# Bonus products of the last two chunks on GpSimd, a bank for the last chunk's rows, and a first expert multiplied in two column halves

### What does this kernel compute?

```python
# B=2, H=8, S=768, DH=48, D=384, E=8, F=1024
for t in range(S):                                   # attention
    cur = einsum('bhd,bhe->bhde', u * k_t, v_t)
    y[t] = einsum('bhd,bhde->bhe', r_t, state + cur)
    state = w * state + einsum('bhd,bhe->bhde', k_t, v_t)
# experts: e is argmax(x @ w_gate), or the token before's expert where sigmoid(x @ w_local) >= 0.5
x = softmax(x @ w_gate)[e] * (relu(x @ w1[e]) @ w2[e])
# gated layer
h = relu(x @ w_in); u, v = h[..., :512], h[..., 512:]
out = (u * (w_spatial @ layer_norm(v) + b_spatial)) @ w_out
```

### What does the change do?

The products of values and bonus of chunks 10 and 11 move from ScalarE to GpSimd, two operations a chunk, and GpSimd's third split of weights comes after them. The last chunk's rows go to bank 0, which the scores no longer need, and not to bank 5; the last attend waits for no earlier rows and logits. The last chunk's bonus matmuls and its bonus copy come earlier, and the last two chunks' transposes come after the last attend. For the first expert the high products of f = 0, 2, 4 and 6 (before: 0 and 2) are done ahead of the low ones, each in two halves of 128 token columns; two filler matmuls ahead of them are gone.

```diff
--- before.py
+++ after.py
@@ -277,6 +277,7 @@
         s_bon = sem("s_bon")
         s_bonus = sem("s_bonus")
         s_vc = sem("s_vc")
+        s_vp = sem("s_vp")
         s_scores = sem("s_scores")
         s_U = sem("s_U")
         s_state = sem("s_state")
@@ -299,6 +300,7 @@
         s_hot = sem("s_hot")
         s_count = sem("s_count")
         s_total = sem("s_total")
+        s_upto = sem("s_upto")
         s_marked = sem("s_marked")
         s_spread = sem("s_spread")
         s_iota = sem("s_iota")
@@ -448,7 +450,7 @@
 
         def y_bank_of(n):
 
-            return bank[4 + n % 2]
+            return bank[4 + n % 2] if n < NC - 1 else bank[0]
 
         tab_r = bank[7][:, :].rearrange("p (m t) -> p m t", m=NP)
 
@@ -614,8 +616,23 @@
                     nc.gpsimd.memset(carried[:, 0:1], 0.0)
                     chain.link(nc.gpsimd.memset(carry[:, :, :], 1.0))
                     nc.gpsimd.memset(carry[:, :, 0:1], 0.0).then_inc(s_const, 1)
-                if n in (5, 7, 9):
+                if n in (5, 7):
                     make_low(pool, (n - 5) // 2)
+
+
+            for n in (NC - 2, NC - 1):
+                q = n % 2
+                if q == 0:
+                    pool.wait_ge(s_slot_v[(n // 2) % 2], 16 * (n // 4 + 1))
+                pool.wait_ge(s_bonus, n + 1)
+                for g in range(2):
+                    done = nc.gpsimd.tensor_tensor(
+                        X[:, n, :].rearrange("p (m g e) -> p m g e", m=NP, g=2)[:, :, g, :],
+                        vN[:, (n // 2) % 2, q, :, 2 * g * DH:(2 * g + 1) * DH],
+                        bonus[:, q * H:(q + 1) * H].rearrange("p (m g a) -> p m g a", m=NP, a=1)[:, :, g, :]
+                        .to_broadcast([P, NP, DH]), ALU.mult)
+                done.then_inc(s_vp, 1)
+            make_low(pool, 2)
 
             def gather_x(e):
                 for t in range(2):
@@ -728,8 +745,11 @@
 
             def rows_of(n):
                 dve.wait_ge(s_y, n + 1)
-                dve.wait_ge(s_vc, n + 1)
-                nc.vector.tensor_tensor(X[:, n, :], bank[4 + n % 2][:, 0:D], X[:, n, :], ALU.add).then_inc(s_X, 1)
+                if n < NC - 2:
+                    dve.wait_ge(s_vc, n + 1)
+                else:
+                    dve.wait_ge(s_vp, n - (NC - 3))
+                nc.vector.tensor_tensor(X[:, n, :], y_bank_of(n)[:, 0:D], X[:, n, :], ALU.add).then_inc(s_X, 1)
 
             def bonus_of(n):
                 q = n % 2
@@ -743,11 +763,14 @@
             dve.wait_ge(s_const, 2)
             for n in range(NC):
                 mask(n)
+                if n == NC - 1:
+                    bonus_of(n)
                 if n:
                     rows_of(n - 1)
                 if (n + 1) % NCB:
                     hand_on(n)
-                bonus_of(n)
+                if n < NC - 1:
+                    bonus_of(n)
                 if n + 2 < NC:
                     decay(n + 2)
             rows_of(NC - 1)
@@ -805,7 +828,7 @@
             dve.wait_ge(s_total, 1)
             nc.vector.tensor_tensor_scan(upto[:, :, :].rearrange("p e c -> p (e c)"),
                                          carry[:, :, :].rearrange("p e c -> p (e c)"), bank[3][:, 0:E * NC], 0.0,
-                                         ALU.mult, ALU.add)
+                                         ALU.mult, ALU.add).then_inc(s_upto, 1)
 
             nc.vector.memset(eps[:, :], 1e-6).then_inc(s_eps, 1)
 
@@ -1057,7 +1080,8 @@
             act.wait_ge(s_tabT, 1)
             nc.scalar.activation(tab_kN[:, :, :].rearrange("p h e -> p (h e)"), bank[5][:, :], ACT.Copy).then_inc(s_tabN, 1)
             for n in range(NC):
-                values_by_bonus(n)
+                if n < NC - 2:
+                    values_by_bonus(n)
                 if n:
                     rowsT_of(n - 1)
                 if (n + 1) % NCB:
@@ -1239,7 +1263,7 @@
                 p, q = divmod(n, 2)
                 pe.wait_ge(s_slot_v[p % 2], 16 * (p // 2 + 1))
                 pe.wait_ge(s_mask, n + 1)
-                if n >= 2:
+                if 2 <= n < NC - 1:
                     pe.wait_ge(s_X, n - 1)
                     pe.wait_ge(s_logit, n - 1)
                 if n % NCB:
@@ -1280,16 +1304,20 @@
             for n in range(NC):
                 if n + 1 < NC:
                     scores_of(n + 1)
-                if n:
+                if 0 < n < NC - 1:
                     rows_transposed(n - 1)
+                if n == NC - 2:
+                    bonus_matmuls(n + 1)
                 attend(n)
-                if n + 1 < NC:
+                if n == NC - 1:
+                    for late in (n - 1, n):
+                        rows_transposed(late)
+                if n + 2 < NC:
                     bonus_matmuls(n + 1)
                     if (n + 2) % NCB:
                         update(n + 1)
                 if n:
                     logits_of(n - 1)
-            rows_transposed(NC - 1)
             logits_of(NC - 1)
 
 
@@ -1345,19 +1373,20 @@
                                  xT_h[:, k, :], xT_l[:, k, :], k, KD - 1)
                 return done
 
-            def up_high(f, w1_h, w1_l):
-
-                rows = slice(f * P, (f + 1) * P)
+            def up_high(f, t, w1_h, w1_l):
+
+                rows, cols = slice(f * P, (f + 1) * P), slice(t * P, (t + 1) * P)
+                at = (f % 2) * BLK + t * P
                 for k in range(KD):
                     for w in (w1_h, w1_l):
-                        mm(bank[f // 2][:, (f % 2) * BLK:(f % 2 + 1) * BLK], w[:, k, rows], xT_h[:, k, :],
-                           start=(k == 0 and w is w1_h), stop=False)
+                        mm(bank[f // 2][:, at:at + P], w[:, k, rows], xT_h[:, k, cols],
+                           start=(t == 0 and k == 0 and w is w1_h), stop=False, skip_group_check=True)
 
             def up_low(f, w1_h):
                 rows = slice(f * P, (f + 1) * P)
                 for k in range(KD):
                     done = mm(bank[f // 2][:, (f % 2) * BLK:(f % 2 + 1) * BLK], w1_h[:, k, rows], xT_l[:, k, :],
-                              start=False, stop=(k == KD - 1))
+                              start=False, stop=(k == KD - 1), skip_group_check=True)
                 return done
 
             def down_matmuls(k, t, w2_h, w2_l):
@@ -1372,13 +1401,11 @@
 
             def up(e):
                 w1_h, w1_l = slots[e % 2][0:2]
-                early = (0, 2) if e == 0 else ()
+                early = (0, 2, 4, 6) if e == 0 else ()
                 if early:
-
-                    pe.wait_ge(s_low["w1"], 1)
-                    pe.wait_ge(s_xh, 2)
                     for f in early:
-                        up_high(f, w1_h, w1_l)
+                        pe.wait_ge(s_low["w1"], f // 4 + 1)
+                        up_high(f, 1, w1_h, w1_l)
                 pe.wait_ge(s_xl, 2 * e + 2)
                 for f in range(KF):
                     if f % 4 == 0:
@@ -1417,7 +1444,12 @@
                 done.then_inc(s_down, 1)
 
             transpose_x(0)
-            stay_warm(2, ident[:, :], 5)
+            pe.wait_ge(s_xh, 1)
+            pe.wait_ge(s_upto, 1)
+            for f in (0, 2, 4, 6):
+                pe.wait_ge(s_low["w1"], f // 4 + 1)
+                up_high(f, 0, *slots[0][0:2])
+            pe.wait_ge(s_xh, 2)
             for e in range(E - 2):
                 up(e)
                 transpose_x(e + 1)
```

### Where does the old version spend its time?

The page is one execution under the profiler, slowest core; times in us unless marked ns, Lnnn a source line. Parts: engine busy times, 40 slices in busy tenths (PEclk is TensorE's granted clock), DMA queues, the critical chain, the costliest instruction groups (busy, mean ns, idle before and its releaser), DMA issues.

```text
span 361.8 us, 7490 instructions
## 1 busy us (share of the span) xinstructions
PE 348.1 (96%) x3114; PEld 333.3 (92%) x3114; DVE 212.9 (59%) x374; ACT 167.9 (46%) x348; POOL 93.2 (26%) x99
## 2 busy tenths in 40 slices
PE   5997999899999999999999999999999999999996
PEld 5897898687999999999999999779999998999996
DVE  7886478467859586858484973672155308315530
ACT  1577488704729283837272371274211337521122
POOL 4985677014202020202020002656300004400000
PEclk9999599999999999999999999999999999999999
DMA  7989969922978495949594401501300120000012
GB/s 221 407 292 403 357 230 352 346 70 66 292 258 287 154 373 165 377 160 367 182 326 143 170 23 40 161 1 41 91 1 2 43 87 2 0 2 0 2 43 87
DMA packets 30533, 59.90 MB, mean 166 GB/s; under 512 B 2737, under 2 KB 18226, under 8 KB 30498
## 3 DMA queue, kind: packets, MB, share of 16 engines
q1 hardware_dynamic: 23426, 45.83, 36.4%
q10 hardware_dynamic: 5216, 7.87, 6.2%
q0 software_dynamic: 1856, 5.70, 5.1%
HBM read 48.97 MB, written 10.42 MB: 164 GB/s over the span
## 4 chain that ended last, share of the span: by engine, by line
PE 83%; DMA 5%; ACT 4%; DVE 3%; issue 3%; SPq 1%; POOL 1%; ACTq 0%; POOLq 0%; DVEq 0%
PE bank L1327 23%; PE bank L1328 23%; PE bank L1329 23%; DMA kT<-k_feat 2%; ACT X L1036 2%; PE bank L1205 2%; PE bank L1255 2%; PE bank L1337 1%; PE bank L1251 1%; DMA XG<-y_dram,y_pos 1%; PE bank L1263 1%; PE bank L1475 1%; PE bank L1272 1%; PE bank L1234 1%; PE bank L1194 1%
## 5 line engine op out<-in xcount | busy, mean ns | idle before, releaser
L421 DVE TENSOR_TENSOR w_l<-raw,w_h 128x1536 fp32r<-128x1536 f32 x29 | 50.5, 1754 | 10.4 <-ACT w_h L416 10.2
L416 ACT ACTIVATE w_h<-raw 128x1536 fp32r<-128x1536 f32 x32 | 47.1, 1486 | 15.9 <-DMA raw<-w 8.8
L1329 PE MATMUL bank<-xT_h,w_l 128*128 128x256 f32 x186 | 52.6, 283 | 0.0
L1328 PE MATMUL bank<-xT_l,w_h 128*128 128x256 f32 x186 | 52.6, 283 | 0.0
L1327 PE MATMUL bank<-xT_h,w_h 128*128 128x256 f32 x186 | 52.6, 283 | 0.0
L1327 PE MATMUL bank<-w_h,hT_h 128*128 128x384 f32 x128 | 43.4, 339 | 0.0
L1329 PE MATMUL bank<-w_h,hT_l 128*128 128x384 f32 x128 | 42.9, 335 | 0.0
L1328 PE MATMUL bank<-w_l,hT_h 128*128 128x384 f32 x128 | 42.8, 334 | 0.0
L622 POOL DMA_INDIRECT x_in<-x_dram,inv x16 | 18.3, 1141 | 90.0 <-PE bank L1337 85.0
L1104 ACT ACTIVATE hT_h<-bank 128x512 fp32r<-128x512 f32 x28 | 16.6, 593 | 45.7 <-PE bank L1329 45.7
L1329 PEld LDWEIGHTS bank<-xT_h,w_l 128*128 128x128 f32 x186 | 35.7, 192 | 0.0
(11 more groups left out here) (215 smaller groups left out, 810.3 us busy)
## 6 DMA issues: line engine op xcount, KB each, us to landing
raw<-w SPq DMA_DIRECT2D x28, 768.0 KB, 7.1
vN<-v_tok SPq DMA_DIRECT2D x6, 576.0 KB, 6.4
rT<-r_feat SPq DMA_DIRECT2D x6, 512.0 KB, 5.9
kT<-k_feat SPq DMA_DIRECT2D x6, 512.0 KB, 7.7
kN<-k_tok SPq DMA_DIRECT2D x6, 512.0 KB, 8.1
raw<-w ACTq DMA_DIRECT2D x4, 768.0 KB, 11.5
y_dram<-y_out SPq DMA_DIRECT2D x16, 192.0 KB, 1.9
y_dram<-zero SPq DMA_DIRECT2D x1, 2496.0 KB
```

Source lines behind the costliest of these rows:

```text
L416: nc.scalar.activation(parts[n][3], raw_of(n), ACT.Copy).then_inc(s_high, 1)
L421: eng.tensor_tensor(low, raw_of(n), high.bitcast(F32), ALU.subtract).then_inc(s_low[kind], 1)
L1328: mm(dst, left_h, right_l, start=False, stop=False)
L1329: return mm(dst, left_l, right_h, start=False, stop=(k == last_k))
```

### What were the times without the change?

| | before |
|---|---|
| median of 3 runs | 362.42 us (361.56 to 363.37) |
| profiled execution, its own time | 363.56 us |
| its span | 361.8 us |
| TensorE busy | 348.1 us, 96% |
| VectorE busy | 212.9 us, 59% |
| ScalarE busy | 167.9 us, 46% |
| GpSimd busy | 93.2 us, 26% |
| chain of waits | TensorE 83%, DMA 5%, ScalarE 4%, VectorE 3%, issue 3% |

### What happened to the run time?

Slower: a run takes 0.71% more time than it did.

The changed kernel takes 364.35 us (median of 8 runs, 363.52 to 366.68), the kernel before, timed beside it, 362.89 us (8 runs, 360.59 to 369.32). The ratio is 1.0071, with a 95% interval of 1.0037 to 1.0106: slower by 0.7%. (Disturbed runs are left out of the ratio, not of the medians.)

The account below looks back on a forecast made before the run. TensorE was taken to bound the kernel (busy 96% of the span), so from the first expert on its delays reach the end. Sum: 362.4 - 2.2 (end of attention) + 2.0 (first expert) = 362.2 us, between 359.8 and 367.4.

Parts of the forecast that it names:

- Slower: Whole kernel: slower by over 0.5%, chance 0.35; strongest way: first expert's 128-column products at plain f32 pace, 367.4 us.
- First expert: First expert's high products: 24 become 48 of 128 columns, each still near 0.12 us, starting earlier: 2.0 us lost.
- End of attention: Last two chunks: without waits for ScalarE, last logit copy moves from 73.05 to about 70.8: 2.2 us gained.
- 0.23 us a product at the plain f32 pace: First expert: 48 products take 11.0 us, end 7.2 us later, kernel 367.4 us; no chance of its own given.
- 0.06 us at half a 256-column one: First expert: 128-column products cost half of 256-column ones, kernel about 359.3 us; no chance of its own given.

### Why was the prediction wrong?

The forecast was no change, 362.2 us, as the sum of 2.2 us gained at the end of attention and 2.0 us lost in the first expert. The kernel became slower, 364.35 us against 362.89 us beside it, ratio 1.0071. Slower had a chance of 0.35, but for another reason than the one that came.

- **The main cause.** With the first expert's part alone the kernel is slower by 0.70% (0.43 to 0.97%), and with the new end of attention alone nothing changes that can be measured (ratio 1.0014, 0.9988 to 1.0041). The loss is paid in full, and the gain that was to balance it doesn't arrive, because TensorE runs out of code: its next block of instructions comes late beside the data, and it stands still for 1.77 us inside the last attend.
- **First expert: right, and nearly in size.** It was argued that a 128-column product costs as much as a 256-column one, because 16-column products of the same type already take about 0.13 us. Measured: 0.111 us, against 0.12 us for 256 columns; the 48 take 5.31 us where 24 take 2.9 us. Their start, 0.7 us earlier against their tokens (forecast 0.9), gives some of it back. Forecast 2.0 us lost; in the trace 1.6 us, by the timed runs 2.5 us (1.6 to 3.5). That the weight load sets this cost, as the forecast took it, was not tested. The two rivals, 0.23 us a product at the plain f32 pace and 0.06 us at half a 256-column one, are both out.
- **End of attention: this step failed.** It was "the last logit copy moves from 73.05 to about 70.8: 2.2 us gained". Its first half came true: ScalarE no longer holds up the last chunks, GpSimd's two products take 0.97 us a chunk, off the path, and the last attend (a chunk's products of scores, values and state) begins 7.5 us after that of chunk 9, where the forecast put it (at 66.7, with chunk 9's at 59.25). Its second half, that the rest follows back to back, did not: the sum took TensorE to be ready whenever its semaphores are, and it stopped for 1.77 us inside the last attend for its own code. From the start of the last attend to the last logit copy 4.1 us were forecast, and it took 71.32 - 64.64 = 6.7 us. From the attend of chunk 9 to the last logit copy it is 13.80 us before and 14.21 us after: no gain, where 2.2 us were forecast.
- **Why the code was late.** TensorE's code arrives in blocks of 256 instructions, and one lasts it about 5 to 7 us here. In the changed kernel the next block was on its way only 4.8 us after the last had been entered, since until then 1.5 MB of data kept the DMA engines full; the packet then took 1.0 us, and 1.2 us more passed until TensorE went on: 7.0 us a block. In the kernel before, the same packet was as late, 4.5 us, but its waits for ScalarE and VectorE stretched that block to 7.3 us, and the packet landed (67.18) 1.8 us before the next block was entered (68.99), so it hid this. The new tail removed the waits and ran into the end of the block.
- **What shows it.** With three weight loads held back and most of the zeros written later, so that the DMA engines carried little beside the last chunks, the new tail has no such pause and the kernel is faster than the kernel before by 0.59% (0.30 to 0.89%). The old tail with the same moves gains 0.06% (-0.09 to 0.20%). So the new tail is worth 1.9 us, close to the 2.2 us forecast, where code arrives in time; in the two traces it takes 11.65 us and 13.71 us from the attend of chunk 9 to the last logit copy, 2.1 us apart. With the three loads alone held back, the pause in the last attend was gone but one of 1.16 us stayed one block earlier, and the time was that of the kernel before (0.9999).
- **What the forecast left out.** It priced only waits for ScalarE. In the kernel before, VectorE's last decayed keys took 3.56 us beside GpSimd's third split of weights (3.45 us), and the mask of chunk 10 came after it. The change moves that split, and the keys then take 0.68 us. Part of the 1.9 us may be owed to this; how much was not tested.
- **What stays open.** In one execution with the new tail alone, TensorE's clock stood at half for 6.8 us behind a pause of 1.49 us. How much of the lost gain is pause, and how much slow clock, differs from execution to execution and was not separated. Lower clocks are also more frequent with the new tail: 16 of its 36 executions, without the first expert's part, had a mean granted clock of 0.994 or more, and of the two controls with the same moves of transfers 19 of 24; why was not tested. And the first expert's part costs 2.5 us by its timed runs, but 2.1 us over its whole trace, 0.6 us of it behind the second expert's transposes, where nothing was changed; neither was followed further.

### What carries over to other kernels?

Before a wait is removed from a stretch of many short matmuls, count the instructions: if the engine would use up a block of code faster than one arrives beside the data that moves, the gain stays out until the transfers are moved away. Look in the timeline for pauses that no semaphore explains, at equal instruction counts, and in the DMA queues for the code packet. Where a VectorE instruction takes far longer than its like, look at what GpSimd does beside it. And price a narrower matmul by the narrowest one of its type in the trace, not by its columns: starting the first halves 0.7 us earlier cost 5.3 - 2.9 = 2.4 us more of products here, as a half costs nearly as much as a whole.

### What did the runs show of the hardware?

- TensorE's code moves in single packets of 16 KB on the queue that the profile calls "instruction", about 1.0 us each, and shares the DMA engines with data. After the block that TensorE entered at 59.83, with the engines full, the next one's packet ran from 64.63 to 65.63; with little traffic such a packet began 0.4 to 0.5 us after the block before was entered. With three loads held back and most of the zeros written later, no pause was left in the last three chunks. The pauses after late packets ended 1.2 to 1.5 us after the packet.
- fp32r products with new weights each time cost nearly the same at both widths here: 0.111 us at 128 columns, 0.12 us at 256. The Trainium skill, "TensorE: Matmul & The Clock Gate", section "Back-to-back issue gap", gives 81 ns for 128 columns in a stream of weight loads and matmuls; in this kernel it is 111 ns, and the measurement decides.
- VectorE's last decayed keys (`k_dec`, 128x512) took 3.45 to 3.56 us in the four kernels with the old tail, where GpSimd's split of 128x1536 elements had begun 0.4 to 0.6 us before, and 0.68 us in the changed kernel, with no split beside them. Where the keys began first (46.33 us, the split 46.37, in the changed kernel), they took 0.68 us and the split 3.96 us, not 3.45: the one that came second took longer.
- A GpSimd product of 128x192 with a broadcast operand takes about 0.5 us (two in 0.97 us), and two of them replace eight activations of together 1.92 us.
